# Routing rewritten between attention and experts of a one-core attention, expert and dense kernel

**Profiler page.** One profiled execution on the slowest core, in us unless ns is written; L12 is line 12 of the kernel. 1 busy time (PEld: TensorE's weight loads), 2 busy tenths in 40 slices (PEclk: granted clock), 3 DMA queues, 4 the chain that ended last, 5 costly groups with the idle time before them and its releaser, 6 DMA issues.

```text
span 949.3 us, 26225 instructions
## 1 busy us (share of the span) xinstructions
PE 869.9 (92%) x10730; PEld 793.1 (84%) x10731; DVE 500.2 (53%) x857; ACT 396.5 (42%) x710; POOL 163.2 (17%) x113
## 2 busy tenths in 40 slices
PE   4889999993269999999999799999999999999996
PEld 3779999993259999999999689989889889899895
DVE  6779999998953443343324292261360450541620
ACT  3567777776033443244325281250350440530510
POOL 0000000004354442535243300000001001001000
PEclk9999999997559999999999899999999999999998
DMA  7356666671324645763476501001001010000000
GB/s 281 105 188 238 238 241 241 239 262 29 129 58 145 152 92 186 157 164 81 170 159 164 95 31 51 17 0 50 17 2 56 8 33 25 8 8 26 1 9 25
DMA packets 45180, 99.18 MB, mean 104 GB/s; under 512 B 11904, under 2 KB 32032, under 8 KB 41184
## 3 DMA queue, kind: packets, MB, share of 16 engines
q1 hardware_dynamic: 40240, 86.02, 29.0%
q0 software_dynamic: 3936, 11.60, 4.4%
q10 hardware_dynamic: 976, 1.18, 0.4%
HBM read 83.84 MB, written 14.96 MB: 104 GB/s over the span
## 4 chain that ended last, share of the span: by engine, by line
PE 68%; DMA 1%; POOL 1%; issue 1%; ACT 0%; DVE 0%; POOLq 0%; DVEq 0%; ACTq 0%
PE h_ps L1238 22%; PE y_banks L1248 21%; PE h_ps L1210 13%; PE y_banks L1223 12%; PE xt_ps L1191 1%; DMA xg<-x_rows,gather_now 1%; POOL yT L1154 0%; ACT xT L1268 0%; PE y_banks L1191 0%; POOL xg L709 0%; POOL out L1167 0%; DVE xT L1339 0%; ACT xg L1264 0%; DVE stage L1409 0%; POOLq L1068 0%
## 5 line engine op out<-in xcount | busy, mean ns | idle before, releaser
L1238 PE MATMUL h_ps<-yT,W 128*128 128x512 f32 x864 | 205.0, 399 | 5.4 <-POOL yT L1154 5.4
L1238 PEld LDWEIGHTS h_ps<-yT,W 128*128 128x128 f32 x864 | 163.9, 190 | 45.1 <-issue 5.8
L1248 PE MATMUL y_banks<-W,g 128*128 128x384 f32 x1152 | 200.7, 335 | 0.0
L1248 PEld LDWEIGHTS y_banks<-W,g 128*128 128x128 f32 x1152 | 199.9, 188 | 0.6
L1315 ACT ACTIVATE relu<-h_ps 128x512 f32<-128x512 f32 x96 | 57.4, 598 | 245.9 <-PE h_ps L1238 245.9
L1210 PE MATMUL h_ps<-xT,W 128*128 128x448 f32 x576 | 122.6, 374 | 1.6 <-DVE xT L1339 1.6
L1223 PE MATMUL y_banks<-h,W 128*128 128x448 f32 x576 | 122.1, 370 | 0.0
L1210 PEld LDWEIGHTS h_ps<-xT,W 128*128 128x128 f32 x576 | 110.6, 192 | 12.4 <-issue 1.8
L1223 PEld LDWEIGHTS y_banks<-h,W 128*128 128x128 f32 x576 | 107.0, 188 | 9.7
L1391 DVE TENSOR_TENSOR relu<-relu 128x512 f32<-128x512 f32 x96 | 66.5, 693 | 78.8 <-ACT g L1319 77.9
L1409 DVE COPY stage<-y_banks 128x384 f32<-128x384 f32 x24 | 13.4, 558 | 164.8 <-PE y_banks L1248 164.8
(11 more groups left out here) (166 smaller groups left out, 1013.7 us busy)
## 6 DMA issues: line engine op xcount, KB each, us to landing
stage<-in_w SPq DMA_DIRECT2D x16, 1536.0 KB, 8.4
V<-in_vs SPq DMA_DIRECT2D x16, 1296.0 KB, 7.9
RK<-in_rkw SPq DMA_DIRECT2D x15, 1160.0 KB, 5.2
y_columns<-y_sb SPq DMA_DIRECT2D x8, 672.0 KB, 3.9
x_rows<-xs SPq DMA_DIRECT2D x32, 144.0 KB, 6.9
yb<-y_columns SPq DMA_DIRECT2D x5, 768.0 KB, 4.3
stage<-in_w_in SPq DMA_DIRECT2D x2, 1536.0 KB, 10.2
stage<-in_w_out SPq DMA_DIRECT2D x2, 1536.0 KB, 11.5
```

The lines of the kernel that those rows point to most:

```text
L1238: ins = pe.matmul(h_ps[f % BANKS][:], w_in_of[wp][:, f // NF1, k, f % NF1 * P:(f % NF1 + 1) * P], yT[yp][:, k, :], start=(k == 0 and i == ...
L1248: ins = pe.matmul(y_ps[s % 2][:, 0:X], g[gp][:, f, s * P:(s + 1) * P], w_out_of[wp][:, f, :], start=(f == 0 and i == 0), stop=(f == NF2 - ...
```

**Timings so far.**

| | us |
|---|---|
| median of 3 runs | 949.87 (946.57 to 950.71) |
| the profiled execution | 951.01 |
| its span, first to last instruction | 949.3 |
| TensorE busy | 869.9 (92%) |
| VectorE busy | 500.2 (53%) |
| ScalarE busy | 396.5 (42%) |
| GpSimd busy | 163.2 (17%) |

**Computes.**

```python
# attention, for each token t
y[:, :, t] = einsum('bhd,bhde->bhe', rt, state + cur)
state = wt[:, :, :, None] * state + einsum('bhd,bhe->bhde', kt, vt)
# experts: x is (3072, 384), 8 experts of width 1024
logits = x @ w_gate
e_idx = argmax(logits, axis=1)
gate_w = softmax(logits)[arange(N), e_idx]
eom = sigmoid(x @ w_output_gate)
out[mask_e] = gate_w * eom[:, e] * (relu(x[mask_e] @ w1[e]) @ w2[e])
# dense, width 2048
r = relu(x @ w_in)
out = (r * r) @ w_out
```

**Patch.** The three blocks become one, so no engine waits for all others between stages. The sum of the logits is two additions by halves, with all but the last batch added ahead. `hot` and what follows lie by expert, then group. The products that count are fp32r and both results are used from PSUM. The rounding to tiles and parts takes two operations each. `in_part`, `numbers` and `spread` are made first for the four parts of the first tile, with tables of their own on TensorE, so that its ids and scales come before the tables of the other 52 columns. These others follow behind, and their last steps stand in `finish_tables`, which VectorE runs behind the low part of the first tile's `xT`. All routing work on GpSimd but the constants and the gather is gone: VectorE makes the low parts of W0's first half behind its chain, GpSimd that of the second half when these are ready. TensorE multiplies ones by ones behind each step of the chain (`stay_warm`). In the expert loop GpSimd makes the whole high part of W2 and starts when VectorE has made the low parts of W1. At the end of the experts GpSimd makes the low part of `yT` ahead of the waits for the last gathers. The second half of the first tile's transposes goes to the banks of `h`.

```diff
-    block = ctx.enter_context(nc.Block())
...
+        link(vec.tensor_tensor(halves[:, 0:B - 1], pairs[:, 0:B - 1, 0:2], pairs[:, 0:B - 1, 2:4], ALU.add))
+        link(vec.tensor_scalar(token[:], first_token[:], token_row, None, ALU.add))
+        for s in range(2):
+            dve.wait_ge(rows_ready[s], N_PAIRS // 2 + LEAD)
+        link(vec.tensor_tensor(halves[:, B - 1], pairs[:, B - 1, 0:2], pairs[:, B - 1, 2:4], ALU.add))
+        link(vec.tensor_tensor(lg[:].rearrange("p (b g) e -> p b (g e)", b=B), halves[:, :, 0], halves[:, :, 1], ALU.add))
...
+        link(vec.tensor_reduce(col["mx"][:], l, AX.X, ALU.max))
+        link(vec.tensor_tensor(tmp[:], l, over(col["mx"][:], wide), ALU.is_equal))
...
+        link(vec.scalar_tensor_tensor(out=tmp[:], in0=tmp[:], scalar=-2.0 * E, in1=ranks, op0=ALU.mult, op1=ALU.add))
+        link(vec.tensor_reduce(col["first"][:], tmp[:], AX.X, ALU.min))
+        at["hot"] = n[0]
+        vec.scalar_tensor_tensor(out=by_group(hot[:]), in0=over(col["first"][:], wide), scalar=2.0 * E, in1=ranks,
+                                 op0=ALU.add, op1=ALU.is_equal).then_inc(hot_ready, 1)
+        one_hot = hot[:].bitcast(F32)
+        vec.tensor_tensor(dl[:], l, over(col["mx"][:], wide), ALU.subtract).then_inc(shifted, 1)
+        dve.wait_ge(hot_ready, 1)
+        link(vec.tensor_tensor(tmp[:], by_group(one_hot), z, ALU.mult))
+        vec.tensor_reduce(col["zs"][:], tmp[:], AX.X, ALU.add).then_inc(zsel, 1)
...
+        dve.wait_ge(counted, 1)
+        at["counted"] = n[0]
+        link(vec.tensor_tensor_scan(upto[:].rearrange("p e t -> p (e t)"), restart[:], tot_ps[:, 0:TILES * E], 0.0, ALU.mult, ALU.add))
+        last = upto[:, :, TILES - 1]
+        kTs = kT[:].rearrange("p (o k) -> p o k", o=1).to_broadcast(by_expert)
+
+        link(vec.tensor_tensor(used[:], over(last, by_expert), kTs, ALU.is_gt))
+        link(vec.tensor_reduce(n_tiles[:], used[:], AX.X, ALU.add))
+        link(vec.tensor_tensor_scan(tiles_upto[:], one8[:], n_tiles[:], 0.0, ALU.mult, ALU.add))
...
+        vec.scalar_tensor_tensor(out=place[:], in0=upto[:], scalar=-(SLOTS - 1) / 2, in1=cnt_ps[:, 0:TILES * E].rearrange("p (e t) -> p e t", e=E),
+                                 op0=ALU.add, op1=ALU.add)
+        link(vec.tensor_tensor(tiles_before[:], tiles_upto[:], n_tiles[:], ALU.subtract))
+        vec.tensor_tensor(bases[:], over(tiles_before[:], [P, E, TILES]), one_hot, ALU.mult)
+        link(vec.tensor_tensor(place[:], place[:], one_hot, ALU.mult))
+        vec.tensor_reduce(col["base"][:], by_group(bases[:]), AX.X, ALU.add)
+        link(vec.tensor_reduce(col["pos"][:], by_group(place[:]), AX.X, ALU.add))
...
+        link(vec.tensor_scalar(tile, pos, 1.0 / SLOTS, MAGIC, ALU.mult, ALU.add))
+        link(vec.tensor_scalar(tile, tile, -MAGIC, ((SLOTS - 1) / 2 - (P - 1) / 2) / (SUB * P - SLOTS), ALU.add, ALU.add))
+        link(vec.scalar_tensor_tensor(out=pos, in0=tile, scalar=float(SUB * P - SLOTS), in1=pos, op0=ALU.mult, op1=ALU.add))
+        link(vec.scalar_tensor_tensor(out=pos, in0=col["base"][:], scalar=float(SUB * P), in1=pos, op0=ALU.mult, op1=ALU.add))
+        link(vec.tensor_scalar(part, pos, 1.0 / P, MAGIC, ALU.mult, ALU.add))
+        link(vec.tensor_scalar(part, part, -MAGIC, None, ALU.add))
+        vec.tensor_tensor(in_part[:, :, 0:SUB], over(part, [P, TILES, SUB]), each(parts[:, 0:SUB], [P, TILES, SUB]), ALU.is_equal)
+        link(vec.scalar_tensor_tensor(out=row, in0=part, scalar=-float(P), in1=pos, op0=ALU.mult, op1=ALU.add))
...
+        def rows_of(half):
+            some, shape = slice(half * (TILES // 2), (half + 1) * (TILES // 2)), [P, TILES // 2, P]
+            vec.tensor_tensor(in_row[:, some], over(row[:, some], shape), each(rows[:], shape), ALU.is_equal).then_inc(row_ready, 1)
...
+            shape = [P, TILES, 2, columns.stop - columns.start]
+            return vec.tensor_tensor(out, in_part[:, :, columns].rearrange("p t (o c) -> p t o c", o=1).to_broadcast(shape),
+                                     scale_parts[:].bitcast(F32).rearrange("p i (t o) -> p t i o", o=1).to_broadcast(shape), ALU.mult)
...
+        vec.tensor_tensor(first_numbers[:], in_part[:, :, the_first], over(token[:], [P, TILES, SUB]), ALU.mult).then_inc(first_ready, 1)
+        for half in range(2):
+            rows_of(half)
...
+        dve.wait_ge(exped, 1)
+        ssum, en, scale = (col[c][:] for c in ("ssum", "en", "scale"))
+        link(vec.tensor_reduce(ssum, ex[:], AX.X, ALU.add))
+        link(vec.tensor_scalar(ssum, ssum, 1e-9, None, ALU.add))
+        dve.wait_ge(exped2, 1)
+        link(vec.scalar_tensor_tensor(out=ssum, in0=en, scalar=1.0, in1=ssum, op0=ALU.add, op1=ALU.mult))
+        link(vec.reciprocal(scale, ssum))
+        link(vec.tensor_copy(scale_parts[:, 0], scale))
+        link(vec.tensor_tensor(scale_parts[:, 1], scale, scale_parts[:, 0].bitcast(F32), ALU.subtract))
+        spread_over(first_spread[:], the_first).then_inc(first_spread_ready, 1)
+
+        dve.wait_ge(first_tabled, 1)
+        vec.tensor_scalar(gather_ids[:, 0:SUB], first_ps[:, 0:SUB], -1.0, 0.0, ALU.add, ALU.max).then_inc(ids_ready, 1)
+        vec.tensor_copy(found[:, 0:SUB], first_ps[:, 0:SUB])
+        link(vec.tensor_tensor(in_part[:, :, the_rest], over(part, [P, TILES, REST]), each(parts[:, the_rest], [P, TILES, REST]), ALU.is_equal))
+        vec.tensor_tensor(numbers[:], in_part[:, :, the_rest], over(token[:], [P, TILES, REST]), ALU.mult).then_inc(numbers_ready, 1)
...
+        vec.tensor_copy(meta[:, 0:E], n_tiles[0:1, :])
+        vec.tensor_copy(meta[:, E:2 * E], tiles_before[0:1, :])
+        link(vec.tensor_tensor_scan(tokens[:, 1:], one8[:], last, 0.0, ALU.mult, ALU.add))
+        vec.tensor_copy(meta[:, 2 * E:3 * E], tokens[0:1, 0:E]).then_inc(meta_ready, 1)
+
+        dve.wait_ge(first_scaled, 1)
+        link(vec.tensor_copy(scale_now[:], first_scale_ps[:, 0:SUB]))
+        vec.tensor_tensor(scale_now[:], scale_now[:], first_scale_ps[:, SUB:2 * SUB], ALU.add).then_inc(scale_ready, 1)
+        spread_over(spread[:], the_rest).then_inc(spread_ready, 1)
+        for i in range(PIECES[0]):
+            cols = slice(i * PIECE, (i + 1) * PIECE)
+            dve.wait_ge(hi_ready, i + 1)
+            vec.tensor_tensor(W0[:, 1, cols], stage[:, cols], W0[:, 0, cols].bitcast(F32), ALU.subtract).then_inc(w_ready[0], 1)
...
+    def finish_tables(dve):
...
+        dve.wait_ge(tabled, 1)
+        link(vec.tensor_copy(found[:, the_rest], tab_ps[:, 0:REST]))
+        vec.tensor_scalar(gather_ids[:, the_rest], found[:, the_rest], -1.0, 0.0, ALU.add, ALU.max)
+        link(vec.tensor_scalar(empty[:], found[:], 0.0, NO_TOKEN + 1.0, ALU.is_equal, ALU.mult))
+        vec.scalar_tensor_tensor(out=scatter_ids[:], in0=found[:], scalar=-1.0, in1=empty[:], op0=ALU.add, op1=ALU.add)
+        dve.wait_ge(scales_tabled, 1)
+        link(vec.tensor_copy(scales[:, the_rest], scale_ps[:, 0:REST]))
+        link(vec.tensor_tensor(scales[:, the_rest], scales[:, the_rest], scale_ps[:, REST:2 * REST], ALU.add))
...
+        link(vec.tensor_scalar(left[:], tokens[:, 0:E], -1.0, float(DENSE), ALU.mult, ALU.add))
+        link(vec.tensor_tensor(fits[:], over(left[:], by_expert), by_kind, ALU.is_gt))
+        link(vec.tensor_tensor(fits[:], fits[:], used[:], ALU.mult))
+        link(vec.tensor_reduce(needed[:], fits[:], AX.XY, ALU.add))
+        vec.tensor_copy(meta[:, 3 * E:3 * E + 1], needed[0:1, :]).then_inc(needed_ready, 1)
...
+
+        nc.gpsimd.affine_select(out=later[:], in_=zeros[:], compare_op=ALU.is_gt, fill=-1.0, base=0,
...
-        for half in range(2):
-            cols = slice(half * HALF_W, (half + 1) * HALF_W)
-            pool.wait_ge(hi_ready, (half + 1) * (HI_PIECES // 2))
-            nc.gpsimd.tensor_tensor(W0[:, 1, cols], stage[:, cols], W0[:, 0, cols].bitcast(F32),
-                                    ALU.subtract).then_inc(w_ready[half], PIECES[half])
-
-        pool.wait_ge(part_ready, 1)
-        for half in range(2):
-            some = slice(half * (TILES // 2), (half + 1) * (TILES // 2))
-            nc.gpsimd.tensor_tensor(numbers[:, some, 0, :], in_part[:, some],
-                                    token_tile[:, some].to_broadcast([P, TILES // 2, PARTS]), ALU.mult).then_inc(numbers_ready[0], 1)
-
-        pool.wait_ge(scale_ready, 1)
-        nc.gpsimd.tensor_tensor(spread[:, :, 1, :], in_part[:], scale_parts[:, 1].bitcast(F32).to_broadcast([P, TILES, PARTS]),
-                                ALU.mult).then_inc(scales_spread[1], 1)
 
         pool.wait_ge(x_stored, 4 * 16 * 2 * B + STORED_AHEAD)
         pool.wait_ge(ids_ready, 1)
         gather(nc, xg, x_dram, gather_ids, x_loaded)
 
+
+        pool.wait_ge(w_ready[0], PIECES[0])
+        pool.wait_ge(hi_ready, HI_PIECES)
+        nc.gpsimd.tensor_tensor(W0[:, 1, HALF_W:], stage[:, HALF_W:], W0[:, 0, HALF_W:].bitcast(F32), ALU.subtract).then_inc(w_ready[1], PIECES[1])
...
+        def stay_warm(steps, products):
+
+            for n in steps:
```

(60 more changed lines are left out.)

280 lines of the change are left out of this document (105 added, 175 removed).

**Predicted.** The prediction took VectorE's routing chain, with TensorE mostly idle, and the wait before dense as the bounds: 21.8 + 7.4 = 29.2 us off 951.0 or the 949.9 median, so 921 us, range 915 to 927.

**Outcome.** The kernel now needs 2.7% less time.

The changed kernel takes 923.33 us (median of 4 executions, 920.35 to 930.50), the kernel before 950.29 in the same set: a ratio of 0.973, interval 0.967 to 0.980. A second set of three rounds with the same two kernels gave 924.83 against 951.34, ratio 0.972 (0.967 to 0.977). By the medians the gain is 27.0 and 26.5 us. The forecast was 921 us, a gain of 29.2. The profiled execution took 920.35 us, the shortest of its four, with a span of 918.5, against 949.3 before: 30.8 us of span.

The account below looks back on a forecast made before the run.

Parts of the forecast that it names:

- The ids of the first tile: Routing: VectorE chain of 16.0 us plus gather_ids 0.2, ids ready at 239.9 against 265.22, 25.3 us earlier.
- Products to hold the clock: TensorE, routing: may hold the clock along the chain, lost in 6 us idle before the first tile; priced at nothing.
- the products do not do what they say: Rival, routing: the clock falls at 228 as before, time still 921 as TensorE's path ends at 256.9; no separate chance.
- Behind the ids: VectorE's remaining tables and W0's first low part take 10.5 us, to 250.4; GpSimd's second-half subtraction 6.7, to 257.2.
- The last wait: Before the first expert product, TensorE waits for GpSimd's W0 subtraction, first tile at 257.3; TensorE's own path ends at 256.9.
- tables and clock matter: Sign that the forecast is wrong: the first expert product waits for an xT low part.
- longer chain: Rival, routing: strided steps, uncovered table, slowed gather, half-clock tables; first tile 259 to 262, 923 to 926; 0.34 with poorer dense step.
- The strided reductions: VectorE routing, in the longer-chain rival: hot, bases and place stored by expert; four strided steps cost up to 1 us.
- The two low parts of W0: Old routing: made on GpSimd, they cost VectorE's chain 2 x 6.4 = 12.7 us.
- A rule weighed: Two-SBUF-input VectorE and SBUF-reading GpSimd instructions exclude each other; finish_tables held up, tile 1's ids at 259.8, rows at 268.
- W2's high part on GpSimd: Expert tiles: GpSimd's copy and subtraction are done 16 us into the tile, ahead of need; worth nothing.
- The dense step: Experts to dense: yT's low part no longer waits for gathers, 4.8 us less idle plus 2.6 of clock, 7.4 us.

Follow-up runs that it names:

- the memsets: 24 one-column GpSimd memsets ahead of its constants, added to the changed kernel with 512-column products in place of the narrow ones; 918.85 us in one execution.

**Why the prediction was right, point by point.**

- **The ids of the first tile** were forecast 16.2 us behind the end of the attention and came at 20.7. The vector chain was right to 0.05 us. What failed is the sentence that TensorE's first table "hides under the scale chain ... done at or before 239.7": it took the first half of the table as done when `in_row` ends. At half clock 24 products need 5.2 us and cannot end before 5.1 behind the first half of `in_row`; without the products the ids are ready 18.0 behind the first logit operation, 1.8 later than forecast. The named bound for this, up to 1 us, was too small.
- **Products to hold the clock** were priced at nothing. They cost 2.7 us by the run without them, since the last of them ended at 238.17, over 3 us after the table could have started. The rival "the products do not do what they say" had the clock right (0.50 throughout) and the price wrong: it said 921 "still", as if their queue were free. The forecast's own story, held along the chain and lost in a 6 us idle time, is wrong in both parts: the clock fell at 225, and TensorE's only wait ahead of the first tile is 1.60 us.
- **Behind the ids**: 10.5 us to the first low part's end were forecast, 11.4 measured; among them is a wait of 1.61 us for the table of the first scales, which the forecast didn't have. The 6.7 us of GpSimd's subtraction are right (6.70). It ends 38.9 us behind the attention's end; forecast 33.5.
- **The last wait** was forecast on that subtraction, with TensorE's path 0.4 us ahead of it. It is the other way round by 1.1 us: the first product waited for an `xT` low part, which the prediction names as the sign that "tables and clock matter". The step that failed is "the scales' table starts at spread (247)": it starts 1.9 us behind the end of `spread`, at 253.30, because TensorE works through four tables of 5.3 us one after the other, and the prediction never summed them. First tile 40.04 us behind the attention's end, against 33.6: the rival "longer chain" had these mechanisms in it (table uncovered, half-clock tables last, a gather slowed), with 2 to 5 us for 6.4. The gather was slowed as that rival said, 3.44 us in place of 0.95, and cost nothing in this kernel.
- **The strided reductions** cost 0.62 and 0.61 us where the plain one takes 0.35 (`c_zs`, 227.63): 0.5 for the two. Writing `hot` by expert (0.62) and the product that reads it (0.60) take longer as well than a plain operation of 192 columns (0.36). The four together are 1.0 us, what the rival allowed for four such steps.
- **The two low parts of W0**: forecast as 12.7 us of the old chain, measured as 12.3 in the new one by putting them back. Right.
- **A rule weighed**: by the Trainium skill, page "SBUF — State Buffer", section "Who interferes with whom", the two operations exclude each other. `dl` 6.74 us and `spread` 8.22 us, each ending right behind or one own duration behind GpSimd's subtraction, agree with it. The prediction used it for operations with two inputs in SBUF; `c_tile<-c_pos`, which has one, was held as well (6.35 us). The subtraction's effect on `finish_tables` did not show, since it was over (261.57) before those began (262.49); several of those steps read PSUM or a single tensor, which a rule for two inputs in SBUF does not reach.
- **W2's high part on GpSimd: nothing.** Right: the tiles did not get longer (30.70).
- **Tiles unchanged at 31.15, dense at 33.60**: wrong by 0.45 and 0.63, in our favour. The prediction took the spacing of products as fixed, although the trace that it read has both spacings (second tile 14.75 us, later ones 15.04). Of the kernels here, all with the changed stages had 229.0 ns in the later dense blocks and both with the old ones 233.3; in the tiles it was 202.7 or 206.7 by program. The first tile's mean granted clock besides is 0.95, where it was 0.91, by the chance moment at which the clock came back.
- **The dense step: 7.4 forecast**, 7.6 measured in the changed kernel (4.6 and 3.0, of which 0.6 is the rate); alone 6.95 by the traces and 7.3 (4.7 to 10.1) by the ratio. Right, with the mechanism: a wait for gathers ahead of work that did not need them.
- **The total.** 29.2 us forecast, 30.8 in the profile, of which 1.0 is the chance position of the attention's end and about 1.2 the chance return of the clock in the first tile; by the medians 27.0 and 26.5. The steps: 21.8 became 15.4, 7.4 became 7.0 without the rate, and 7.5 us came from the rate and the first tile, which no step had. The number is right, but the routing step gave less than three quarters of what was forecast, and the difference was made up by the rate of the products, which the prediction did not have: that part is luck.

A better kernel is not shown. With 512-column products and the memsets one execution took 918.85 us, 4.35 below the median without them, of which the spacing explains 3.2; but one of the four executions without them took 918.94.

**What to carry to other kernels.**

When a chain on one engine is shortened, add up the queue of the engine beside it at the clock that it will really have: four tables of 24 small products took 21 us at half clock, of which the sum had one, and removing one brought no gain, since the gathers came last instead. Filler products are not free: look in the timeline at when the last of them ends, and in the windows at whether the granted clock moved, before keeping them. What repeats from execution to execution (the distance between two events) says more here than the total, which moves with the attention's end and with the moment at which the clock comes back. And before an effect of 0.3 to 0.5% is put down to an edit, compare the spacing of products in loops that the edit does not touch.

**What the hardware did that was not expected.**

- In the changed kernel, with TensorE busy 13.65 of 14 us by products of 192 columns and fewer, the granted clock was 0.50; with 512-column products and 13.28 of 17 us busy it was 1.00. In one execution with 12 more 128-column products at the first step it was 1.00 too, up to the microsecond from 233. So these rows do not say what holds it. From 242 us to the transposes of the first tile it was 0.50 to 0.51 in all kernels with the changed routing, with one 512-column product to three table products too; in that kernel it came back in the microsecond from 264, during the last table, whose 24 products took 3.09 us.
- At half clock a product of 4, 8, 52 or 104 columns takes the same time from start to start, 213 ns (5.12 us from table to table for 24 of them): a table costs 5.2 to 5.3 us whatever its width.
- A GpSimd subtraction of 3072 columns held up VectorE operations until its end, also one with a single tensor as input (`c_tile<-c_pos`, 6.35 us in place of 0.18). VectorE operations that read one tensor from PSUM were not held beside it: `xT<-xt_ps,xT` took 0.96 us at 260.83.
- An indirect DMA's issue on GpSimd took 3.44 us in place of 0.95 beside VectorE's `spread` (two inputs from SBUF), and 3.50 beside its W low parts. The Trainium skill, page "SBUF — State Buffer", section "Who interferes with whom", infers that such a VectorE operation does not stall the writing of descriptors; the measurement says that it held the issue until 0.8 us behind its end. An issue that began first was not held: in the kernel with 512-column products the fourth began 0.15 us ahead of `spread`, and the four took 1.52, 0.96, 0.94 and 0.91.
- The spacing of the same products has discrete values: 202.7 or 206.7 ns at 448 columns, 229.0 or 233.3 at 512. Three programs showed theirs in two executions each. In one execution of the kernel before and in the one with 12 more products it changed between two passes of the same loop.
